# Maxout rows in the experts' order: y stored densely by GpSimd, plain loads, the first group turned behind the last product, the gate at the output, outputs scattered

## The chip, the cores and the metric

The kernel runs on one core of one Trainium2 chip. Its metric is the device time of one execution in microseconds (us): the median of three runs, 962.38 (962.09 to 963.81). The engines of a core work side by side and wait for each other on semaphores: TensorE (PE, with its weight loads as PEld), VectorE (DVE), ScalarE (ACT), GpSimd (POOL) and SyncE (SP), which here only starts DMAs.

## What is computed

Attention with sinks and a window over 4 x 768 positions and 8 heads gives x with 3072 rows of 512. Of the rest this is what matters:

```python
def _moe_ref(x, modality_id, w_gate, modality_bias, w1, w2):
    logits = x @ w_gate + modality_bias[modality_id]
    e_idx = np.argmax(logits, axis=1)
    ...
    gate_w = probs[np.arange(N), e_idx]
    for e in range(E):                       # 8 experts
        mask = e_idx == e
        h = np.maximum(x[mask] @ w1[e], 0.0)         # 512 -> 1024
        out[mask] = gate_w[mask, None] * (h @ w2[e])  # 1024 -> 512

def _moe2_ref(x, w1, w2, w3, w_out):
    h = np.maximum(np.maximum(x @ w1, x @ w2), x @ w3)   # 512 -> 768
    return h @ w_out                                     # 768 -> 512
```

The gate of a row is a positive number, so it may be applied to the row before the second part or to its output.

## The kernel before

Every float32 product of the two matrix parts is made of three products of halves (`hi` and `lo`, lines 606 to 608): an operand is rounded into `hi` by ScalarE, and VectorE subtracts to get `lo`.

The time falls into four stages. Up to about 203 us runs attention. While it ends, the rows are routed: GpSimd scatters the rows of x into `x_sorted`, where each expert has a stretch of its own (`CAP` rows), and tables of the tiles are made on VectorE. Then come the **pairs**: the 3072 rows fill 26 tiles of 128 rows, since three experts have rows (1567, 1497 and 8), and a tile belongs to one expert. Two tiles make a pair. Pair 0 is written out; the others run in a loop over pairs 1 to 15, whose body stands under a test of the number of tiles, which is known only on the chip (lines 693 to 695 for TensorE). In a pair TensorE makes the up products of two tiles, turns h (line 635) and the next x (601), and makes the down products; VectorE copies each result tile into `y` (1417), and ScalarE's queue stores it into `y_sorted`, with the tile's number as its place (982).

The last stage is the **groups**: 6 groups of 512 rows of the original order go through the maxout part. GpSimd gathers a group's rows from `y_sorted` into `yr` by `pos_out` (503); before group 0 it waits until all y are stored (497). VectorE multiplies by the gate (1487), TensorE turns the group (`turn_y`, 717), ScalarE and VectorE split it into `yT_hi` (1016) and `yT_lo` (1494). For each of six column blocks f of the weights, TensorE makes three maxout products into banks that alternate by f, VectorE takes the maxima (1515, 1518); then TensorE projects, ScalarE copies the result into `o_sb` (1037) and SyncE stores it. The maxout weights are split between the stages: `split_m` (905 on ScalarE, 1480 on VectorE), and `mo_hi`, `mo_lo`.

The order within an engine is the order of the code. Under `near` the whole program stands twice (for two forms of the mask); each engine runs one copy and at its end branches over the other (line 819 on TensorE).

## Time and profile before

| what | us |
|---|---|
| median of three runs | 962.38 (962.09 to 963.81) |
| span of the profiled execution | 960.66 |
| pairs in the loop | 243.56 to 538.14 |
| last down product's end to first maxout product | 538.14 to 556.26 |
| six groups, to the last product's end | 556.26 to 957.11 |
| TensorE matmul busy | 919.7 (96%) |
| VectorE, ScalarE, GpSimd busy | 391.3, 307.8, 96.1 |

Times within the trace count from the span's start. A program's span is a little under its device time. The busy shares are averages over stages of different kinds; the page's chain of waits names what ended last at each step.

### The profile page before, as it was taken

The numbers are of one execution on the slowest core, as the hardware profiler recorded it, in microseconds if no ns is written. First come the engines' busy times: TensorE is split into PE (matmuls) and PEld (weight loads), VectorE is DVE, ScalarE is ACT, GpSimd is POOL, SyncE is SP. The second block draws the span as 40 slices with busy tenths as digits, with TensorE's granted clock in tenths as the row PEclk, the third lists the DMA queues.
The fourth block names the chain that finished last, engine by engine and source line by source line (L and its number), as shares of the span: only waits on it lengthen the run. The fifth ranks groups of instructions, "written<-read, shape, count | busy, mean of one in ns | idle before, by whom it ended". The sixth has DMA issues, their size and how long they took to land.

```text
span 960.7 us, 15602 instructions
## 1 busy us (share of the span) xinstructions
PE 919.7 (96%) x5140; PEld 749.8 (78%) x5140; DVE 391.3 (41%) x1190; ACT 307.8 (32%) x759; POOL 96.1 (10%) x177
## 2 busy tenths in 40 slices
PE   5999999969999999999999499999999999999998
PEld 3787878744788888888888378888888888888886
DVE  6778778838322225422224653123124023132120
ACT  5777777733311114211113341211212112112111
POOL 3112222313000000000000310100100000000000
PEclk9999999989999999999999799999999999999999
DMA  4455664365611113311111220200200200000001
GB/s 141 156 189 186 224 220 147 117 220 194 212 44 44 44 44 131 131 42 38 41 44 44 81 73 1 77 12 1 87 0 11 77 0 11 34 1 23 23 0 47
DMA packets 32869, 77.01 MB, mean 80 GB/s; under 512 B 4400, under 2 KB 6448, under 8 KB 32816
## 3 DMA queue, kind: packets, MB, share of 16 engines
q1 hardware_dynamic: 21440, 48.50, 14.9%
q0 software_dynamic: 6080, 19.93, 6.8%
q10 hardware_dynamic: 5296, 7.92, 2.2%
q8 instruction: 28, 0.46, 0.2%
q14 instruction: 25, 0.20, 0.1%
HBM read 52.74 MB, written 23.59 MB: 79 GB/s over the span
## 4 chain that ended last, share of the span: by engine, by line
PE 73%; DMA 1%; POOL 0%; DVE 0%; issue 0%; ACT 0%; ACTq 0%; POOLq 0%
PE bank L606 23%; PE bank L608 23%; PE bank L607 23%; PE bank L635 2%; PE bank L717 1%; PE bank L601 1%; POOL yr L503 0%; DMA yr<-y_sorted,pos_out 0%; DMA y_sorted<-y 0%; DVE yT_lo L1494 0%; DVE y L1417 0%; DVE xT_lo L1399 0%; ACT yT_hi L1016 0%; ACT o_sb L1037 0%; DVE yr L1487 0%
## 5 line engine op out<-in xcount | busy, mean ns | idle before, releaser
L608 PE MATMUL bank<-yT_hi,m_lo 128*128 128x512 f32 x432 | 168.3, 390 | 0.0
L607 PE MATMUL bank<-yT_lo,m_hi_b 128*128 128x512 f32 x288 | 112.2, 389 | 0.0
L606 PE MATMUL bank<-yT_hi,m_hi_b 128*128 128x512 f32 x288 | 112.2, 389 | 0.0
L1515 DVE TENSOR_TENSOR b_sb<-bank,a_sb 128x512 f32<-128x512 f32 x36 | 24.9, 692 | 188.1 <-PE bank L608 188.1
L608 PEld LDWEIGHTS bank<-yT_hi,m_lo 128*128 128x128 f32 x432 | 81.1, 188 | 16.7
L1022 ACT ACTIVATE gT_hi<-g_sb 128x512 fp32r<-128x512 f32 x36 | 22.7, 632 | 200.1 <-DVE g_sb L1518 200.1
L606 PE MATMUL bank<-w_hi,xT_hi 128*128 128x512 f32 x192 | 76.3, 397 | 1.6 <-DVE xT_lo L1399 1.3
L606 PE MATMUL bank<-w_hi,hT_hi 128*128 128x512 f32 x192 | 75.9, 395 | 0.0
L608 PE MATMUL bank<-w_hi,xT_lo 128*128 128x512 f32 x192 | 75.1, 391 | 0.0
L607 PE MATMUL bank<-w_lo,xT_hi 128*128 128x512 f32 x192 | 74.9, 390 | 0.0
L608 PE MATMUL bank<-w_hi,hT_lo 128*128 128x512 f32 x192 | 74.8, 390 | 0.0
L607 PE MATMUL bank<-w_lo,hT_hi 128*128 128x512 f32 x192 | 74.8, 389 | 0.0
L1123 DVE CUSTOM_DVE_ANT_0 masked<-bank,masks 128x264 f32<-128x264 f32 (+1 forms) x192 | 67.1, 404 | 16.3 <-PE bank L528 16.0
L528 PE MATMUL bank<-kT,qT 64*128 64x264 f32 (+2 forms) x384 | 54.6, 405 | 10.5 <-DMA kT<-in_k_t 7.6
L607 PEld LDWEIGHTS bank<-yT_lo,m_hi_b 128*128 128x128 f32 x288 | 54.1, 188 | 11.2
L606 PEld LDWEIGHTS bank<-yT_hi,m_hi_b 128*128 128x128 f32 x288 | 54.1, 188 | 11.2
L606 PE MATMUL bank<-yT_hi,m_hi_a 128*128 128x512 f32 x144 | 56.2, 390 | 1.5 <-DVE yT_lo L1494 1.5
L606 PE MATMUL bank<-mo_hi,gT_hi 128*128 128x512 f32 x144 | 56.5, 392 | 0.0
L607 PE MATMUL bank<-mo_lo,gT_hi 128*128 128x512 f32 x144 | 56.1, 390 | 0.0
L608 PE MATMUL bank<-mo_hi,gT_lo 128*128 128x512 f32 x144 | 56.1, 390 | 0.0
L607 PE MATMUL bank<-yT_lo,m_hi_a 128*128 128x512 f32 x144 | 56.1, 389 | 0.0
L851 ACT ACTIVATE probs_a<-masked,row_min 128x264 f32<-128x264 f32 (+2 forms) x96 | 46.3, 484 | 30.0 <-DVE row_min L1123 29.9
(215 smaller groups left out, 1516.0 us busy)
## 6 DMA issues: line engine op xcount, KB each, us to landing
w_sb<-in_moe_w SPq DMA_DIRECT2D x6, 2048.0 KB, 10.1
xr<-x_sorted POOLq DMA_DIRECT2D x28, 256.0 KB, 3.0
y_sorted<-y ACTq DMA_DIRECT2D x26, 256.0 KB, 2.0
kT<-in_k_t SPq DMA_DIRECT2D x16, 400.0 KB, 7.4
qT<-in_q_t SPq DMA_DIRECT2D x16, 384.0 KB, 6.0
v_in<-in_v_p SPq DMA_DIRECT2D x16, 384.0 KB, 3.1
out<-o_sb SPq DMA_DIRECT2D x24, 256.0 KB, 2.0
m_sb<-in_moe_w SPq DMA_DIRECT2D x6, 768.0 KB
```

Source lines behind the costliest of these rows:

```text
L528: pe.matmul(bank[2 * (n % 2) + hd][:, 0:win_of(t)], qT[g % 2][rows, t * P:(t + 1) * P], kT[g % 2][rows, win_at(t):win_at(t) + win_of(t)], ...
L601: mm = pe.transpose(bank[3 + par][:, c * P:(c + 1) * P], xr[par][:, c * P:(c + 1) * P], ident[:, :])
L606: pe.matmul(psum, a_hi, b_hi, start=first, stop=False)
L607: pe.matmul(psum, a_hi, b_lo, start=False, stop=False)
L608: return pe.matmul(psum, a_lo, b_hi, start=False, stop=last)
L635: mm = pe.transpose(bank[(5, 1)[par] + n][:, c * P:(c + 1) * P], h[par][:, f * P:(f + 1) * P], ident[:, :])
L717: mm = pe.transpose(bank[Y_BANK[t]][:, c * P:(c + 1) * P], yr[par][:, t, c * P:(c + 1) * P], ident[:, :])
L851: last = act.activation(probs[n % 4][:, hd, 0:win_of(t)], masked[n % 2][:, hd, 0:win_of(t)], ACT.Exp, bias=row_min[:, n % 2, hd:hd + 1], s ...
L1022: act.activation(gT_hi[:, f, :], g_sb[:, f % 2, :], ACT.Copy).then_inc(gT_hi_made, 1)
L1123: dve.tensor_tensor_reduce(out=masked[n % 2][:, hd, 0:win_of(t)], in0=bank[2 * (n % 2) + hd][:, 0:win_of(t)], in1=masks[:, min(t, 2), 0:wi ...
L1515: dve.tensor_tensor(b_sb[:, f % 2, :], bank[b0 + 1][:, :], a_sb[:, f % 2, :], ALU.max).then_inc(b_kept, 1)
```

## The change

The y tiles are stored without gaps in the experts' order into `y_dense`: a tile's last rows, where it isn't full, are overwritten by the next tile, so each store waits for the one before. GpSimd's queue makes these stores, in place of ScalarE's. A group is then 512 rows that lie together, and SyncE loads it with one plain DMA; group 0 once 12 tiles are stored, the others when all are. TensorE turns group 0 right behind the last down product. The zeroing of the spare rows of `y_sorted` goes.

The gate and the original row of every token, the `marks`, are scattered into the same order by GpSimd, three of 24 scatters in each of pairs 1 to 8, and loaded back by row. The gate becomes the scale of ScalarE's copy into `o_sb`, VectorE's multiplication goes, and the outputs are scattered to their rows by GpSimd. The tables for this (`dense_order`, with `pos_out`) are made by VectorE in pair 1.

Pairs 1 to 11 run in a loop without a test; pairs 12 to 15 are written out, each nested in the test of the one before (`rest`). With 26 tiles pair 12 runs, and the test in front of pair 13 branches over what is written for 13 to 15.

On TensorE, at the end of the pairs, the order of before is this (the last three down products, the loop's branch, the turning of group 0, the first maxout product):

```order
L606 MATMUL bank0<-w2_hi,hT_hi1 128x512
L607 MATMUL bank0<-w2_lo,hT_hi1 128x512
L608 MATMUL bank0<-w2_hi,hT_lo1 128x512
L695 UNCONDITIONAL_BRANCH
L694 REGISTER_ALU
L694 COMPARE_AND_BRANCH
L717 MATMUL bank2<-ident,yr0 128x128 x4
L717 MATMUL bank3<-ident,yr0 128x128 x4
L717 MATMUL bank4<-ident,yr0 128x128 x4
L717 MATMUL bank1<-ident,yr0 128x128 x4
L759 UNCONDITIONAL_BRANCH
L759 ISA
```

And now, where the products are those of pair 15, which is written last and isn't run with 26 tiles:

```order
L646 MATMUL bank0<-w2_hi,hT_hi1 128x512
L647 MATMUL bank0<-w2_lo,hT_hi1 128x512
L648 MATMUL bank0<-w2_hi,hT_lo1 128x512
L747 UNCONDITIONAL_BRANCH
L811 TENSOR_LOAD n_tiles
L811 ISA x2
L769 MATMUL bank2<-ident,yr0 128x128 x4
L769 MATMUL bank3<-ident,yr0 128x128 x4
L769 MATMUL bank4<-ident,yr0 128x128 x4
L769 MATMUL bank1<-ident,yr0 128x128 x4
L813 UNCONDITIONAL_BRANCH
L813 ISA
```

What stands behind the last product is the same turning, behind a load of a count; in the program three more pairs lie between pair 12 and it.

On VectorE, ahead of the pair loop, before (the tables' last operations, then the splits of the first weights, then `xT_lo` of tile 2):

```order
L1435 TENSOR_SCALAR n_tiles<-pairs_i 128x1
L1437 TENSOR_SCALAR shift<-base 128x8
L1438 TENSOR_TENSOR moved<-onehots,shift 128x192
L1440 TENSOR_REDUCE pos_y<-moved 128x24
L1441 TENSOR_TENSOR pos_out<-pos_y,pos 128x24
L1277 TENSOR_TENSOR w1_lo<-w1_sb,w1_hi 128x1024 x4
L1449 TENSOR_TENSOR w2_lo<-w2_sb,w2_hi 128x1024 x4
L1399 TENSOR_TENSOR xT_lo0<-bank3,xT_hi0 128x512
```

And now, at the same place:

```order
L1491 TENSOR_SCALAR n_tiles<-pairs_i 128x1
L1492 TENSOR_SCALAR n_tiles<-pairs_i 128x1
L1493 TENSOR_SCALAR n_tiles<-pairs_i 128x1
L1333 TENSOR_TENSOR w1_lo<-w1_sb,w1_hi 128x1024 x4
L1455 TENSOR_TENSOR xT_lo0<-bank3,xT_hi0 128x512
L1504 TENSOR_TENSOR w2_lo<-w2_sb,w2_hi 128x1024 x4
```

The operations of `pos_out` have moved behind this, and `xT_lo0` stands ahead of `w2_lo`.

The diff, cut to its core (declarations, the bodies that only moved into `pair`, and the calls of `group` are left out):

```diff
+    FIRST_TILES = 12
+    SURE = NT // 2
...
-    y_sorted = nc.dram_tensor("y_sorted", (TMAX * P, DM), F32, kind="Internal").ap()
+    y_dense = nc.dram_tensor("y_dense", (N + P, DM), F32, kind="Internal").ap()
+    marks_sorted = nc.dram_tensor("marks_sorted", (N, 2), I32, kind="Internal").ap()
...
-            def store(g):
-                for t in range(GT):
-                    sp.wait_ge(o_kept, GT * g + t + 2)
-                    sp.dma_start(out[bass.ds((GT * g + t) * P, P), :], o_sb[:, t, :]).then_inc(out_stored, 16)
...
+            def load_y(g, par):
+                sp.dma_start(yr[par][:, :, :], y_dense[bass.ds(g * GN, GN), :].rearrange("(t p) d -> p t d", p=P)
+                             ).then_inc(gathered[par], 16)
+            sp.wait_ge(y_stored, 16 * FIRST_TILES)
+            load_y(0, 0)
+            stored = sp.value_load(n_tiles[0:1, 2:3], min_val=32, max_val=16 * TMAX)
+            sp.wait_ge(experts_done, 1)
+            sp.wait_ge(y_stored, stored)
+            load_y(1, 1)
+            for g in range(2, G):
+                sp.wait_ge(y_turned, GT * (g - 1))
+                load_y(g, g % 2)
...
-            pool.wait_ge(pos_out_ready, 1)
-            stored = pool.value_load(n_tiles[0:1, 2:3], min_val=33, max_val=16 * TMAX + 1)
-            with pool.Fori(1, TMAX // 2) as i:
...
+            def store_y(j, par, at, first=False):
+                pool.wait_ge(y_kept, j + 2)
+                if not first:
+                    pool.wait_ge(y_stored, 16 * j)
+                pool.dma_start(y_dense[bass.ds(at, P), :], y[par][:, :]).then_inc(y_stored, 16)
+            def store_pair(i):
+                for par in range(2):
+                    store_y(2 * i + par, par, pool.value_load(tab_i[0:1, 2, bass.ds(2 * i + par, 1)], min_val=0, max_val=N))
+            def scatter_marks(t):
+                pool.indirect_dma_start(
+                    out=marks_sorted[:, :], out_offset=bass.IndirectOffsetOnAxis(ap=pos_out[:, t:t + 1], axis=0),
+                    in_=marks[:, t, :], in_offset=None).then_inc(marks_scattered, 16)
+            def load_pair(i):
+                for par in range(2):
+                    pool.wait_ge(x_turned, 2 * i + par + 1)
+                    load_x(row_of(2 * i + 2 + par), par)
+            for par in range(2):
+                store_y(par, par, par * P, par == 0)
+            for i in range(1, SURE):
+                load_pair(i)
+                if i == 1:
+                    pool.wait_ge(marks_made, 1)
+                    pool.wait_ge(pos_out_ready, 1)
+                    pool.wait_ge(dense_ready, 1)
+                for t in range(3 * (i - 1), min(3 * i, NT)):
+                    scatter_marks(t)
+                store_pair(i)
+            pool.wait_ge(marks_scattered, 16 * NT)
+            pool.dma_start(marks_by_row[:, :, :], marks_sorted.rearrange("(t p) w -> p t w", p=P)).then_inc(marks_loaded, 16)
+            def rest(i):
                 with pool.If(nt > 2 * i):
-                    for par in range(2):
-                        pool.wait_ge(x_turned, 2 * i + par + 1)
-                        load_x(row_of(2 * i + 2 + par), par)
-            pool.wait_ge(y_stored, stored)
-            pool.sem_inc(results_there, 1)
-            pool.wait_ge(results_there, 1)
-            def gather(g, par):
+                    load_pair(i)
+                    store_pair(i)
+                    if i + 1 < TMAX // 2:
+                        rest(i + 1)
+            rest(SURE)
+            loaded = pool.value_load(n_tiles[0:1, 3:4], min_val=32, max_val=16 * (TMAX // 2 + 1))
+            pool.wait_ge(x_loaded[1], loaded)
+            pool.sem_inc(last_x_there, 1)
+            pool.wait_ge(marks_loaded, 16)
+            for g in range(G):
                 for t in range(GT):
+                    pool.wait_ge(o_kept, GT * g + t + 2)
                     pool.indirect_dma_start(
-                        out=yr[par][:, t, :], out_offset=None, in_=y_sorted[:, :],
-                        in_offset=bass.IndirectOffsetOnAxis(ap=pos_out[:, g * GT + t:g * GT + t + 1], axis=0)
-                    ).then_inc(gathered[par], 16)
-            gather(0, 0)
-            gather(1, 1)
-            for g in range(2, NT // GT):
-                pool.wait_ge(y_turned, GT * (g - 1))
-                gather(g, g % 2)
+                        out=out[:, :], out_offset=bass.IndirectOffsetOnAxis(ap=marks_by_row[:, g * GT + t, 1:2], axis=0),
+                        in_=o_sb[:, t, :], in_offset=None).then_inc(out_stored, 16)
+                pool.wait_ge(out_stored, 16 * GT * (g + 1))
+                pool.sem_inc(o_free, 1)
...
+                def pair(i):
+                    up(i, 0)
+                    up(i, 1)
+                    turn_h(i, 0)
+                    turn_h(i, 1)
+                    turn_x(i + 1, 0)
+                    pe.wait_ge(y_kept, 2 * i + 1)
+                    down(i, 0, 7)
+                    down(i, 1, 0)
+                def rest(i):
                     with pe.If(nt > 2 * i):
-                        up(i, 0)
-                        up(i, 1)
-                        turn_h(i, 0)
-                        turn_h(i, 1)
-                        turn_x(i + 1, 0)
-                        pe.wait_ge(y_kept, 2 * i + 1)
-                        down(i, 0, 7)
-                        down(i, 1, 0)
-                def turn_y(g, par, last_g):
+                        pair(i)
+                        if i + 1 < TMAX // 2:
+                            rest(i + 1)
+                with pe.Fori(1, SURE) as i:
+                    pair(i)
+                rest(SURE)
...
+                def turn_y(g, par, i, last_g):
+                    pe.wait_ge(gathered[par], 16 * (i + 1))
                     for t in range(GT):
-                        pe.wait_ge(gated, GT * g + t + 1)
+                        if last_g is None and Y_BANK[t] == 3:
+                            pe.wait_ge(xT_lo_made, turned)
...
+                turn_y(0, 0, 0, None)
...
-                def store_y(j, par):
-                    act.wait_ge(y_kept, j + 2)
-                    act.dma_start(y_sorted[bass.ds(j * P, P), :], y[par][:, :]).then_inc(y_stored, 16)
-                act.sem_inc(y_stored, 1)
-                act.wait_ge(y_zeroed, 32)
+                keep_xT(1, 0)
                 act.wait_ge(down_done, 2)
                 act.activation(y[0][:, :], bank[7][:, :], ACT.Copy).then_inc(y_kept, 1)
-                store_y(0, 0)
-                keep_xT(1, 0)
                 act.wait_ge(maxout_loaded, 128)
                 for f in range(2):
                     split_m(f)
                 act.wait_ge(down_done, 3)
                 act.activation(y[1][:, :], bank[0][:, :], ACT.Copy).then_inc(y_kept, 1)
-                store_y(1, 1)
...
+                        act.activation(o_sb[:, t, :], bank[t % 2][:, :], ACT.Copy,
+                                       scale=marks_by_row[:, bass.ds(GT * g + t, 1), 0:1].bitcast(F32).rearrange("p a b -> p (a b)")
+                                       ).then_inc(o_kept, 1)
+                keep_yT(0)
                 act.wait_ge(experts_done, 1)
-                for f in range(2, 4):
-                    split_m(f)
-                keep_yT(0)
-                for f in range(4, F3C):
+                for f in range(2, F3C):
                     split_m(f)
                 act.activation(mo_hi[:, :, :], mo_sb[:, :, :], ACT.Copy).then_inc(m_hi_made, 1)
+                act.wait_ge(marks_loaded, 16)
+                act.wait_ge(last_x_there, 1)
...
-                step(dve.tensor_scalar(shift[:, :], base[:, :], -1.0, None, ALU.mult))
-                step(dve.tensor_tensor(moved[:, :, :], onehots[:, :, :, :].rearrange("p b t e -> p (b t) e"),
-                                       shift[:, None, :].broadcast_to([P, NT, E]), ALU.mult))
-                step(dve.tensor_reduce(pos_y[:, :], moved[:, :, :], AX.X, ALU.add))
-                dve.tensor_tensor(pos_out[:, :], pos_y[:, :], pos[:, :], ALU.add).then_inc(pos_out_ready, 1)
+                step(dve.tensor_scalar(n_tiles[:, 2:3], pairs_i[:, :], 32.0, None, ALU.mult))
+                step(dve.tensor_scalar(n_tiles[:, 3:4], pairs_i[:, :], 16.0, 16.0, ALU.mult, ALU.add))
+                step(dve.tensor_scalar(n_tiles[:, 4:5], pairs_i[:, :], 2.0, 1.0, ALU.mult, ALU.add))
+                dve.sem_inc(ends_ready, 1)
                 split_first_w1()
                 dve.wait_ge(up_done, 5)
                 dve.sem_inc(w1_split, 1)
+                keep_xT(1, 0)
...
-                keep_xT(1, 0)
...
+                def dense_order():
+                    step(dve.tensor_tensor(less_t[:, :, :], less[:, :, :], cnt[:, None, :].broadcast_to([P, E, E]), ALU.mult))
+                    step(dve.tensor_reduce(c_start[:, :], less_t[:, :, :], AX.X, ALU.add))
+                    step(dve.tensor_tensor(shift[:, :], c_start[:, :], first_row[:, :], ALU.subtract))
...
+                    step(dve.tensor_copy(tab_i[:, 2, :], tab_f[:, 2, :]))
+                    step(dve.tensor_tensor(moved[:, :, :], onehots[:, :, :, :].rearrange("p b t e -> p (b t) e"),
...
+                    dve.tensor_tensor(pos_out[:, :], pos_y[:, :], pos[:, :], ALU.add).then_inc(pos_out_ready, 1)
+                    dve.sem_inc(dense_ready, 1)
...
+                    if between:
+                        between()
...
-                def scale_y(g, par, i):
-                    for t in range(GT):
-                        if t == 0:
-                            dve.wait_ge(gathered[par], 16 * GT * (i + 1))
-                        dve.tensor_scalar(yr[par][:, t, :], yr[par][:, t, :], gate[:, bass.ds(GT * g + t, 1)], None,
-                                          ALU.mult).then_inc(gated, 1)
...
+                pair(1, dense_order)
+                with dve.Fori(2, SURE) as i:
+                    pair(i)
+                split_m(0)
+                def rest(i):
+                    with dve.If(nt > 2 * i):
+                        pair(i)
+                        if i + 1 < TMAX // 2:
+                            rest(i + 1)
+                rest(SURE)
+                dve.sem_inc(experts_done, 1)
...
-                for f in range(4):
-                    split_m(f)
```

## Rows read from the trace of the kernel before

**Rows 1.** Windows: stretch, length, busy of PE, PEld, DVE, ACT, POOL; clock; DMA; GB/s.
```profile
243.00:538.00 295.00, 294.16 (x1440) 246.47 (x1440) 96.92 (x136) 68.35 (x113) 12.33 (x23) 1.00 0.20 67
...
540.00:542.00 2.00, 0.00 (x0) 0.00 (x0) 1.93 (x4) 0.65 (x2) 0.07 (x1) 0.67 0.31 114
554.00:555.00 1.00, 0.79 (x6) 0.56 (x4) 0.77 (x2) 0.74 (x3) 0.00 (x0) 0.83 0.86 197
```

**Rows 2.** Chain that ended last, from pairs to groups: start, length, what.
```profile
537.90 0.24 PE bank L608
...
538.16 0.70 DVE y L1417
...
539.04 2.02 DMA y_sorted<-y
...
541.93 1.52 POOL yr L503
...
547.31 3.55 DMA yr<-y_sorted,pos_out
...
556.26 0.50 PE bank L606
```

**Rows 3.** Timeline (start, length, instructions), turning of h in the last pair.
```profile
524.88 1.91 PE L635 MATMUL bank<-ident,h 128*128 128x128 f32 x16
...
525.51 2.07 ACT L977 ACTIVATE hT_hi<-bank 128x512 fp32r<-128x512 f32 x4 [0.52 <-PE bank L635]
526.14 2.49 DVE L1410 TENSOR_TENSOR hT_lo<-bank,hT_hi 128x512 fp32r<-128x512 f32 x4 [0.37 <-ACT hT_hi L977]
```

**Rows 4.** TensorE's branches by line: count, ns min/median/max, first and last start.
```profile
L694 PEldq COMPARE_BRANCH  x4: 86/218/219, 535.3 to 537.6; - x4
...
L759 PEldq COMPARE_BRANCH  x2: 76/146/216, 686.6 to 820.6; - x2
...
L819 PEldq COMPARE_BRANCH  x1: 3484/3484/3484, 952.9 to 952.9; - x1
```

**Rows 5.** Timeline, splits of the maxout weights and first product of f = 2.
```profile
541.35 3.23 ACT L905 ACTIVATE m_hi_b<-m_sb 128x512 fp32r<-128x512 f32 x6 [7.57 <-issue]
...
543.69 3.70 DVE L1480 TENSOR_TENSOR m_lo<-m_sb,m_hi_b 128x512 fp32r<-128x512 f32 x6
...
561.24 3.36 DVE L1505 TENSOR_TENSOR mo_lo<-mo_sb,mo_hi 128x3072 fp32r<-128x3072 f32 x1 [0.48 <-ACT mo_hi L1046]
...
572.73 0.39 PE L606 MATMUL bank<-yT_hi,m_hi_b 128*128 128x512 f32 x1
```

**Rows 6.** Timeline ahead of the pair loop.
```profile
229.76 1.18 POOL L477 DMA_DIRECT2D xr<-x_sorted  x2 [4.53 <-DMA x_sorted<-x_rows,pos]
...
231.65 0.17 DVE L1437 TENSOR_SCALAR shift<-base 128x8 f32<-128x8 f32 x1
...
232.84 4.63 DVE L1277 TENSOR_TENSOR w_lo<-w_sb,w_hi 128x1024 fp32r<-128x1024 f32 x4
...
235.67 0.35 ACTq L982 DMA_DIRECT2D y_sorted<-y  x1
...
237.72 4.63 DVE L1449 TENSOR_TENSOR w_lo<-w_sb,w_hi 128x1024 fp32r<-128x1024 f32 x4 [0.26 <-DVE w_lo L1277]
...
238.85 0.60 ACT L968 ACTIVATE xT_hi<-bank 128x512 fp32r<-128x512 f32 x1 [3.21 <-PE bank L601]
...
242.51 0.69 DVE L1399 TENSOR_TENSOR xT_lo<-bank,xT_hi 128x512 fp32r<-128x512 f32 x1 [0.15 <-DVEq L1452]
...
243.56 0.47 PE L606 MATMUL bank<-w_hi,xT_hi 128*128 128x512 f32 x1 [1.31 <-DVE xT_lo L1399]
```

**Rows 7.** The page's DMA issues: count, KB each, median us from issue to landing.
```profile
xr<-x_sorted POOLq DMA_DIRECT2D x28, 256.0 KB, 3.0
...
out<-o_sb SPq DMA_DIRECT2D x24, 256.0 KB, 2.0
```

**Rows 8.** GpSimd's scatters of x rows by line, columns as in rows 4.
```profile
L452 POOL DMA_INDIRECT x_sorted<-x_rows,pos x24: 956/960/1169, 92.3 to 224.1; - x24
```

More of the change, by code:

```diff
@@ L51, in build_program @@
     GN = GT * P
+    FIRST_TILES = 12
+    SURE = NT // 2
+    assert FIRST_TILES * P - E * (P - 1) >= GN and FIRST_TILES <= 2 * SURE
     G = NT // GT
@@ L69, in build_program @@
         pos_out = sb(ctx, "pos_out", [P, NT], I32)
-        gate = sb(ctx, "gate", [P, NT])
-        tab_i = sb(ctx, "tab_i", [P, 2, TW], I32)
+        marks = sb(ctx, "marks", [P, NT, 2], I32)
+        marks_by_row = sb(ctx, "marks_by_row", [P, NT, 2], I32)
+        tab_i = sb(ctx, "tab_i", [P, 3, TW], I32)
         rank_i = sb(ctx, "rank_i", [P, E], I32)
-        n_tiles = sb(ctx, "n_tiles", [P, 3], I32)
+        n_tiles = sb(ctx, "n_tiles", [P, 5], I32)
         pairs_i = sb(ctx, "pairs_i", [P, 1], I32)
@@ L110, in build_program @@
         expert_no = sb(one, "expert_no", [P, E])
-        first_row = sb(one, "first_row", [P, E])
         logits = sb(one, "logits", [P, QT, E])
@@ L189, in build_program @@
         tm_c = sb(one, "tm_c", [P, TW, E])
-        tab_f = sb(one, "tab_f", [P, 2, TW])
+        tab_f = sb(one, "tab_f", [P, 3, TW])
+        c_start = sb(one, "c_start", [P, E])
         rank16 = sb(one, "rank16", [P, E])
@@ L219, in build_program @@
         mo_hi = sb(three, "mo_hi", [P, F3C, DM], F32R)
-        yr = [sb(three, f"yr{i}", [P, GT, DM]) for i in range(2)]
+        yr1 = sb(three, "yr1", [P, GT, DM])
         yT_hi = sb(three, "yT_hi", [P, KC, GN], F32R)
@@ L228, in build_program @@
         o_sb = sb(three, "o_sb", [P, GT, DM])
+        spare_d = sb(three, "spare_d", [P, SPARE_D])
+        yr = [sb(three, "yr0", [P, GT, DM]), yr1]
         three.close()
@@ L332, in _ @@
             between += halves(mo_sb, rows(m_wout), F3C, maxout_loaded)
-            for c in range(2):
-                at = slice((NT + c * (TMAX - NT) // 2) * P, (NT + (c + 1) * (TMAX - NT) // 2) * P)
-                between.append((y_sorted[at, :].rearrange("(t p) d -> p t d", p=P),
-                                zeros[:, None, :].broadcast_to([P, (TMAX - NT) // 2, DM]), y_zeroed))
             assert len(between) <= PAIRS - 2
@@ L437, in _ @@
             pool.sem_inc(consts_made, 1)
+            pool.iota(marks[:, :, 1], pattern=[[P, NT]], base=0, channel_multiplier=1).then_inc(marks_made, 1)
             def spread_sinks(n):
@@ L1203, in choose_gate @@
                 step(dve.tensor_scalar(gsum[:, :], gsum[:, :], 1e-9, None, ALU.add))
-                step(dve.reciprocal(gate[:, b * QT:(b + 1) * QT], gsum[:, :]))
+                step(dve.reciprocal(marks[:, b * QT:(b + 1) * QT, 0].bitcast(F32), gsum[:, :]))
             def choose(b):
@@ new lines, in pair @@
+                def pair(i, between=None):
+                    flag_1 = first_of(2 * i + 1)
+                    split_w1(2 * i + 1, flag_1, lambda: keep_xT(i, 1))
+                    split_w2(2 * i, first_of(2 * i))
+                    keep_h(i, 0)
+                    keep_h(i, 1)
+                    keep_hT(i, 0)
+                    keep_hT(i, 1)
+                    keep_xT(i + 1, 0)
+                    split_w1(2 * i + 2, first_of(2 * i + 2))
+                    split_w2(2 * i + 1, flag_1)
+                    if between:
+                        between()
+                    keep_y(i, 0, 7)
+                    keep_y(i, 1, 0)
@@ L1495, in keep_yT @@
                                           yT_hi[:, :, at].bitcast(F32), ALU.subtract).then_inc(yT_lo_made, 1)
-                for f in range(4):
-                    split_m(f)
-                scale_y(0, 0, 0)
                 keep_yT(0)
-                for f in range(4, F3C):
+                for f in range(1, F3C):
                     split_m(f)
@@ L1505, in tail, with group @@
                 dve.tensor_tensor(mo_lo[:, :, :], mo_sb[:, :, :], mo_hi[:, :, :].bitcast(F32), ALU.subtract).then_inc(m_lo_made, 1)
-                def group(g, par, i, last=False):
+                def group(g, last=False):
                     for f in range(F3C):
@@ L1521, in group @@
                                           ).then_inc(gT_lo_made, 1)
-                        if f == F3C - 3 and not last:
-                            scale_y(g + 1, 1 - par, i + par)
                     if not last:
                         keep_yT(g + 1)
-                with dve.Fori(0, G // 2 - 1) as i:
-                    group(2 * i, 0, i)
-                    group(2 * i + 1, 1, i)
-                group(G - 2, 0, G // 2 - 1)
-                group(G - 1, 1, G // 2 - 1, last=True)
+                with dve.Fori(0, G - 1) as g:
+                    group(g)
+                group(G - 1, last=True)
             with dve.If(near > 0):
```

94 lines of the change are left out of this document (43 added, 51 removed).

## Prediction

> **What bounds the kernel now.** I read the windows first, then the chain of waits across the seam between the two halves of the tail, then the timeline on both sides of it. From 243 to 538 us, the pair loop, TensorE is busy 294.16 of 295 us at full clock, while VectorE, ScalarE and GpSimd are busy for a third of it or less [rows 1]. So in the pairs only TensorE's own instructions cost time. The maxout groups behind it look alike on the page. The chain shows the one place where another resource sets the end: the last down product ends at 538.14 (537.90 + 0.24) and the first maxout product starts at 556.26. In the **18.12 us** between, the last y is copied, stored (2.02), gathered by GpSimd (from 541.93, the last gather with its landing 3.55), scaled, turned and split, each step released by the one before [rows 2]. Two smaller places are costed in parts 2 and 3: TensorE waits before the pair loop for VectorE's `xT_lo`, and behind ScalarE's last copy stands only the store.
>
> **Part 1: the seam.** The store, the gathers and the scaling leave the path: group 0 is now rows 0 to 511 in the experts' order, stored after 12 tiles and loaded many pairs ahead by SyncE. Left are 16 transposes, ScalarE's four `yT_hi` and VectorE's four `yT_lo`. The nearest row for that sequence is the turning of `h`, which has the same four banks and shapes: TensorE starts at 524.88, ScalarE 0.63 later, VectorE 1.26 later, and VectorE's four take 2.49 [rows 3]. The first product waits for all four, so it comes 1.26 + 2.49 = 3.75 us after the first transpose. If TensorE goes straight on at 538.14, that is 538.14 + 3.75 = **541.9**.
>
> It doesn't quite, I think. The loop over pairs 1 to 15, whose body was skipped for 13 to 15, has become a loop over 1 to 11 and four nested pairs written out. After pair 12, TensorE tests the count and jumps forward over three unrolled pairs (790 instructions, counted in the built program) to code that it hasn't run. The trace of before has TensorE branches of three kinds [rows 4]: those of the pair loop, 218 ns in the median; that of the group loop, 216 ns at most, which goes back over some 1,250 instructions that had been run; and one, L819, forward to code not run, 3484 ns. The new jump is like the third in kind and like the second in length. I take the third, 3.48 us. TensorE's sequencer runs ahead of its array: before, it takes the loop's branch at 535.3, while the last product ends at 538.14 [rows 2, 4]. So the jump lasts from 535.3 to 538.8. Some 0.7 us of register loads and waits follow in front of the transposes (my allowance, two to three branches' worth), and these start at 539.5. Restart: 539.5 + 3.75 = 543.25, rounded up to **543.4** for the hand-overs. Gain of the seam: 556.26 - 543.4 = **12.9 us**; without a jump that costs, 14.4.
>
> VectorE jumps too, over 202 instructions, right behind its last y copy (538.16). A stall of 3.48 would end at 541.6; its `yT_lo` would start at 540.8 otherwise, so this is worth 0 to 0.8 us. I take 0, since the distance is a sixth of the group loop's. ScalarE had been idle for 7.57 us when it began on `m` at 541.35 [rows 5], so its jump starts near 533.8 and 3.48 us of it are hidden.
>
> The Trainium skill, page "Runtime: NRT & Kernel Launch", section "Instruction fetch mechanics", says that a taken branch whose target isn't in the current two-page window forces a fetch before execution goes on, with 256 instructions to a page. By that rule TensorE's 790 stall and VectorE's 202 may not, which is the sum as I make it. But the row of 216 ns for 1,250 instructions back speaks against a window of two pages, and the same section gives TensorE room for 2,048 instructions; by that figure the target could be there already, which is the first rival.
>
> **What is late next.** VectorE and ScalarE now split most of `m` behind the turning: VectorE 15 pieces at 3.70/6 each, 9.3, then `mo_lo` 3.36, then two maxima, 1.4: 14.0 us. Before, the third column block (f = 2), the first to reuse banks, started at 572.73, 16.47 behind the first product [rows 2, 5]. 14.0 fits with 2.4 to spare. ScalarE's 12 pieces at 3.23/6 and `mo_hi` (it takes no longer than `mo_lo`) are about 10 us, ahead of VectorE.
>
> **Part 2: the start of the pairs.** TensorE's first pair product waits for `xT_lo`, which stands on VectorE behind `w2_lo` (237.72, 4.63) [rows 6]. The change puts it ahead of `w2_lo`, and moves the four operations of `pos_out` (from 231.65 to 232.84, 1.2 us) into pair 1, against two new small ones. `w1_lo` then ends some 0.8 earlier, at 236.7, and `xT_lo` follows `xT_hi` (238.85 + 0.60 = 239.45), so it is done at about 240.2 instead of 243.2. TensorE had been idle for 1.31 in front of its first product there [rows 6], and this goes whole: **-1.3 us** (bounds -1.3 and 0). `w2_lo` now ends near 244.9; it is first needed half a pair on, near 257. The twelve operations of `dense_order`, some 4 us, stand on VectorE in pair 1, ahead of copies that wait for TensorE, and VectorE is idle two thirds of a pair.
>
> **Part 3: the end.** The last output store by SyncE takes 2.0 us to land [rows 7]. It becomes an indirect store by GpSimd: the nearest row with all of it is the last gather of the seam, 3.55 from issue to landing [rows 2]: **+1.5**. Below: only the issue differs, 0.96 [rows 8] against 0.35 for a plain one on ScalarE's queue [rows 6], +0.6. Above: 0.96 and the wait for the last of the x scatters to land, 4.53 [rows 6], 5.5 - 2.0 = +3.5.
>
> **Part 4: what lies beside.** GpSimd takes over the 26 y stores, each waiting for the one before; 24 scatters of the marks (0.96 each, three a pair); and the x loads queue behind them. In a pair it issues two loads, three scatters (2.9) and two stores; the second store waits for the first's 2 us and the last y of its pair. So the next x loads go out about 2 us into the next pair and land 3.0 later [rows 7]. That x is turned right behind `h` (524.88 + 1.91 in the last pair [rows 3]), which is 13.1 us into a pair: twelve pairs fill 243.56 to 538.14, 24.5 us each. So 8 us of cover; if it went, TensorE would wait for whatever is over. The gate as a scale in the output copy, SyncE's plain 1 MB loads a group ahead and the dropped zeroing are hidden by TensorE: 0 each.
>
> **Sum.** -12.9 - 1.3 + 1.5 = **-12.7 us**. The profiled execution spans 960.66, the median of the runs is 962.38; the 1.7 between them isn't touched, so 962.38 - 12.7 = **949.7** (a profile of 948.0).
>
> **Rivals.**
> (B) The jump costs TensorE what its other branches cost, 0.2 us. For: the 216 ns over 1,250 instructions. Against: that code had been run. Restart 541.9: 962.38 - 14.4 - 1.3 + 1.5 = **948.2**.
> (C) The clock falls in the new gap. Before, TensorE stopped at 538.14 and the granted clock was 0.67 of full in 540 to 542; it worked again from about 551.4, and in 554 to 555 the clock was 0.83, so some 3 us passed at half speed [rows 1]. Now TensorE has two short gaps with transposes between. If the clock falls there, 3 us at 1.2 instead of 2.4 GHz lose 1.5: **951.2**. For: the gaps together are 4 to 5 us. Against: each is only some 2.
> (T) The end at its upper bound, 3.5 for 1.5: **951.7**.
> (D) The change doesn't do what it says: group 0 is in fact late, since its rows wait for the last stores. Then 0.7 us of copy, a store (2.02), a load (3.0) and some 1.5 of issues stand in front of the 3.75: restart at 549.1, a gain of 7.2 for 12.9: **955.4**. Against: the load waits for 12 tiles alone, which are there in pair 6.
> (E) Slower: GpSimd's one queue becomes the bound of the pair. It starves TensorE if the x loads go out later than 10.2 us into the pair (13.1 - 3.0), 8 us later than I reckon; from there each further us costs 1 us in each of 11 pairs. 1.2 more in a pair eats the gain, 1.4 more gives 962.4 - 12.7 + 15.4 = **965.1**. For: five waits a pair in one queue. Against: GpSimd is busy 12.33 of the pairs' 295 us [rows 1], and the scatters add some 23.
>
> **How the numbers follow.** Forecast 0.50, B 0.18, C 0.18, T 0.06, D 0.03, E 0.05. The range has to hold forecast, B, C and T with their bounds: at the low end B with the tail at +0.6, 947.3; at the high end the forecast with the start's gain void (951.0) or C with VectorE's stall (952.0), and half a us more for what the allowances leave open: **947.4 to 952.5**. What a measurement of this kernel can tell from no change is about 0.2%, 1.9 us. Faster by more: all but E, 0.95. E at a price of 1.0 to 1.3 us a pair ends within it, 0.02, and above that slower, 0.03.
>
> **What would show it.** First maxout product 5.3 us behind the last down product (3.8 if B, and then no branch of 3 us near 535); granted clock 1.00 in the 6 us after it (C if near a half); no idle time before the first pair product; the pairs' pace as before; last landing 3.5 us behind its issue. The prediction is wrong if a wait for `xr` stands in the pairs, if VectorE's splits hold up f = 2 of group 0, or if the pace of the groups changes.

## The result and the profile after

The changed kernel takes **951.41 us** (median of four runs, 950.54 to 952.68) where the kernel before, on the same chips, takes 963.10 (962.09 to 964.51). The ratio is 0.988, with an interval of 0.9865 to 0.9894: 11.7 us less. Forecast were 949.7, in a range of 947.4 to 952.5. Measured again beside the last experiments, it was 951.65 against 963.44 (0.9877, 0.9861 to 0.9892).

The profiled execution spans 951.15 us. It is the slowest of the four, so its parts add up to less gain than the medians. Part by part, from the two profiles (a product's time is its start; the second profile of the changed kernel is that of the later measurement):

| part | before | after | after, again | change | forecast |
|---|---|---|---|---|---|
| first product of the pair loop at | 243.56 | 242.12 | 241.55 | -1.4, -2.0 | -1.3 |
| from there to the last down product | 294.17 | 294.59 | 293.96 | +0.4, -0.2 | 0 |
| last down product's end to first maxout product | 18.12 | 5.55 | 5.71 | -12.6, -12.4 | -12.9 |
| groups, first to last product | 400.44 | 400.49 | 400.51 | 0 | 0 |
| last product to the span's end | 3.95 | 8.01 | 8.03 | **+4.1** | +1.5 |
| span | 960.66 | 951.15 | 950.15 | -9.5, -10.5 | -12.7 |

The seam came out nearly as reckoned; the end cost 2.6 us more than reckoned. The two profiles don't show all of the medians' 11.7. The first row varies enough for the rest: over the profiles of the changed kernel and its variants the first pair product stands anywhere from 239.7 to 242.3. Before has one profile, 243.56, so how much of that row the change brings beyond the 1.3 us of idle time can't be told.

The chain of waits over the seam of the changed kernel (start, length, what) answers [rows 2]:

```profile
536.86 0.24 PE bank L648
...
537.20 2.80 issue
...
540.11 2.49 DVE yT_lo L1570 x4
...
542.65 0.50 PE bank L646
```

Store, gather and scaling are gone. Between the last product and VectorE's `yT_lo` stands "issue": time in which the engine waited for nothing that the profile shows. The instructions by line show what it was (ns min/median/max, first and last start; L747 is TensorE's test in front of a written-out pair, L1556 VectorE's, L1563 VectorE's first instruction behind its jump):

```profile
L747 PEldq COMPARE_BRANCH  x2: 77/1931/3785, 508.6 to 534.2; - x2
...
L1556 DVEq COMPARE_BRANCH  x2: 43/53/63, 512.9 to 537.1; - x2
...
L1563 DVEq EVENT_SEMAPHORE  x1: 21/21/21, 540.0 to 540.0; - x1
```

The test in front of pair 12 isn't taken and costs 77 ns; the one in front of pair 13 is taken and holds TensorE for 3785 ns from 534.2, like L819 of [rows 4]. And VectorE, whose taken branch stands at 537.1, starts nothing behind it until 540.0, 2.9 us later (its last y copy, already queued, runs until 537.82). The timeline has the turning in the same place:

```profile
538.67 1.96 PE L769 MATMUL bank<-ident,yr 128*128 128x128 f32 x16 [1.58 <-issue]
...
539.36 2.06 ACT L1070 ACTIVATE yT_hi<-bank 128x512 fp32r<-128x512 f32 x4 [6.61 <-PE bank L769]
540.11 2.48 DVE L1570 TENSOR_TENSOR yT_lo<-bank,yT_hi 128x512 fp32r<-128x512 f32 x4 [2.29 <-ACT yT_hi L1070]
```

The steps of 0.69, 0.75 and 2.48 us are close to those of [rows 3], 0.63, 0.63 and 2.49. At the end, the timeline and then, by line, the closing instructions of GpSimd (L554 is its wait for the stores to land; with the DRAIN of L64 each engine's program ends):

```profile
943.56 0.69 ACT L1091 ACTIVATE o_sb<-bank,marks_by_row 128x512 f32<-128x512 f32 x1 [3.39 <-PE bank L648]
944.52 0.97 POOL L550 DMA_INDIRECT out<-o_sb,marks_by_row  x1 [3.11 <-ACT o_sb L1091]
```
```profile
L554 POOLq EVENT_SEMAPHORE  x6: 17/17/17, 613.8 to 947.3; - x6
...
L64 POOLq DRAIN  x1: 3584/3584/3584, 947.3 to 947.3; - x1
```

The last store has landed at 947.3, 2.7 us behind its issue. Then GpSimd drains for 3.58 us, and all engines wait for it; the DRAINs of the other four took 0.07 to 0.77 us here. In the kernel before, GpSimd's DRAIN stood at 741 us, beside the groups, and cost nothing (the first line is its last gather):

```profile
745.41 0.95 POOL L503 DMA_INDIRECT yr<-y_sorted,pos_out  x1 [0.30 <-issue]
```
```profile
L59 POOLq DRAIN  x1: 11641/11641/11641, 741.4 to 741.4; - x1
```

### The profile page after: what moved, and what is told of

It is laid out like the page before. It is cut to its first block, busy times and chain, and to the rows that moved or that the text cites. A ratio compares the mean times of both kernels' runs of the same rounds, so it can differ in the third digit from the quotient of the medians.

```text
span 951.1 us, 15323 instructions
## 1 busy us (share of the span) xinstructions
PE 918.1 (97%) x5140; PEld 748.1 (79%) x5140; DVE 383.8 (40%) x1176; ACT 309.8 (33%) x759; POOL 136.8 (14%) x228
## 4 chain that ended last, share of the span: by engine, by line
PE 91%; DMA 4%; DVE 2%; issue 1%; POOL 1%; ACT 0%; POOLq 0%; DVEq 0%
PE bank L646 23%; PE bank L648 23%; PE bank L647 23%; PE bank L568 5%; PE bank L615 4%; PE bank L582 4%; PE bank L590 2%; PE bank L675 2%; PE bank L703 2%; DMA xr<-x_sorted 2%; PE bank L641 1%; PE bank L603 1%; PE bank L712 1%; PE bank L769 1%; DMA x_sorted<-x_rows,pos 1%
## 5 line engine op out<-in xcount | busy, mean ns | idle before, releaser
L550 POOL DMA_INDIRECT out<-o_sb,marks_by_row x24 | 23.3, 972 | 382.8 <-ACT o_sb L1091 328.0
```

The source lines that it names most:

```text
L550: pool.indirect_dma_start(out=out[:, :], out_offset=bass.IndirectOffsetOnAxis(ap=marks_by_row[:, g * GT + t, 1:2], axis=0), in_=o_sb[:, t, ...
```

## The experiments

All edits are made to the changed kernel. Gaps are from the last down product's end to the first maxout product, 5.55 us there. Where no median is given, a kernel was run once. The start alone moves such a time by up to 2.6 us, so the readings go by the traces. Times not named below: 950.07 us with VectorE's work ahead of its jump, 950.60 with both, 949.28 with SyncE's wait, 947.36 without the scatter at the end, 956.60 with the marks scattered twice, 951.05 with the x loads first.

### Which of the two jumps counts

**TensorE's transposes ahead of its jump.**

```diff
+                def rest(i):
+                    with pe.If(nt < 2 * i + 1):
+                        turn_y(0, 0, 0, None)
                     with pe.If(nt > 2 * i):
                         pair(i)
                         if i + 1 < TMAX // 2:
                             rest(i + 1)
+                        else:
+                            turn_y(0, 0, 0, None)
...
-                turn_y(0, 0, 0, None)
```

> Only TensorE's order at the end of the pairs is changed: the transposes of group 0 stand in the fall-through of a test right behind each pair that can be the last, ahead of the jump. In the changed kernel the gap from the last down product to the first maxout product was 5.55 us, TensorE's branch 3.785 us, and VectorE's branch at 537.14 was followed by nothing until 540.00. Theory (both engines stall in their jumps, and the two stalls lie beside each other): the transposes start 0.1 us behind the last product, but VectorE is back only 2.9 us behind it, so the gap is 5.4: at most 0.2 us shorter. Rival (only TensorE stalls, VectorE merely waited for ScalarE): the gap is 3.8 to 4.2, 1.4 to 1.7 us off the time.

**VectorE's work ahead of its jump**, in the same manner (`experts_done`, `keep_yT(0)`, the splits of m and `mo_lo` in front of each test).

> Only VectorE's order is changed: its four yT_lo of group 0, the splits of the maxout weights and mo_lo stand in the fall-through, ahead of VectorE's jump. Theory (both stall) and rival (only TensorE stalls): the gap stays at 5.5 us, since the transposes still start 1.6 us behind the last product; VectorE's first yT_lo waits for ScalarE alone. If VectorE's stall were the only one that counts, the gap would be below 5.

**Both.**

> TensorE's and VectorE's orders are both changed, as in the two kernels before. Theory (two stalls side by side, each covering the other): the gap falls to 3.8 to 4.2 us, 1.4 to 1.7 us off the time, though each change alone gives nothing. Rival (only TensorE stalls): the same gap as with TensorE's change alone. Second rival (code that runs for the first time is slow wherever it stands): the gap stays above 5.

Measured gaps: 5.62, 5.18 and 3.63 us. Each edit alone gives nothing or little (of the 0.4 with VectorE's edit, 0.2 is a shorter branch of TensorE in that execution, 3.54 us), both together give 1.9. The start of the last down product and of the first maxout product, with both:

```profile
536.39 0.39 PE L648 MATMUL bank<-w_hi,hT_lo 128*128 128x512 f32 x1
...
540.42 0.50 PE L646 MATMUL bank<-yT_hi,m_hi_a 128*128 128x512 f32 x1 [1.90 <-DVE yT_lo L1561]
```

By line, with TensorE's edit alone (L803 is its test, L1565 VectorE's first instruction behind its jump):

```profile
L803 PEldq COMPARE_BRANCH  x2: 73/1924/3774, 507.6 to 535.2; - x2
...
L1565 DVEq EVENT_SEMAPHORE  x1: 21/21/21, 538.8 to 538.8; - x1
```

TensorE's jump still takes 3.77 us, but from 535.2, with the transposes already queued in front. They start at 535.67, right behind the last product. VectorE is back only at 538.8, 2.9 us behind its last y copy, and the first product waits for it. So the stalls lie side by side, and the theory of two stalls holds. The rival that the code is slow wherever it stands falls with the third kernel, whose clock stayed up as well (the first 4 us behind its gap; length, busy, clock):

```profile
540.42:544.40 3.98, 3.98 (x17) 3.30 (x18) 3.98 (x7) 3.98 (x9) 0.00 (x0) 1.00 0.44 123
```

With TensorE's edit alone the time was 952.97 us, longer than the changed kernel's, because the groups took 401.97 us: the granted clock stood at half in the first 3.2 us behind the gap (window: length, busy, clock):

```profile
541.40:544.60 3.20, 3.14 (x7) 2.48 (x8) 3.20 (x7) 3.20 (x7) 0.00 (x0) 0.50 0.80 220
```

That is the rival of the falling clock, at its price (1.5 us); below it comes back.

**A shorter jump.**

```diff
-                        if i + 1 < TMAX // 2:
+                        if i + 1 < SURE + 2:
                             rest(i + 1)
...                                              # the same for the other engines
```

> The nested pairs end at pair 13, so the jump behind pair 12 goes over one pair that isn't run (TensorE 263 instructions, VectorE 67) in place of three (790 and 202). It leaves out the code for counts over 28 tiles, which this input hasn't. Theory A (any forward jump to code not yet run stalls): TensorE's branch takes 3.4 to 3.8 us and the gap between products stays at 5.4 to 5.6. Theory B (the code just ahead is in the engine already, as far as a page or two): the branch takes 0.2, VectorE is back at once, and the gap is 3.8 to 4.1, 1.5 to 1.8 us off.

The gap was 3.63. The time, 950.29 us, shows little of it, since the clock fell behind the gap and the groups took 402.09. By line, the same instructions as above:

```profile
L747 PEldq COMPARE_BRANCH  x2: 77/211/345, 506.5 to 532.1; - x2
...
L1556 DVEq COMPARE_BRANCH  x2: 43/53/63, 510.8 to 535.1; - x2
...
L1563 DVEq EVENT_SEMAPHORE  x1: 21/21/21, 535.6 to 535.6; - x1
```

TensorE's taken branch costs 0.345 us over 263 instructions and 3.4 to 3.8 over 790; VectorE, which branched at 535.1, is back after some 0.6 us over 67 instructions, and needs 2.9 to 3.2 over 202 in the kernels with the long jump. So a forward branch to code that hasn't run doesn't stall by itself; how far ahead that code lies decides, and theory B holds. Distance alone doesn't stall either: TensorE's branch over 1,250 instructions back, to code that had run, took 216 ns [rows 4]. Where between these distances the stall begins wasn't tried, and it needn't be the same for the two engines. The Trainium skill, page "Runtime: NRT & Kernel Launch", section "Instruction fetch mechanics", says that a branch out of the window of two pages of 256 instructions forces a fetch. TensorE's two forward jumps agree with it. VectorE's stall over 202 instructions, nearer than one such page, and TensorE's 216 ns over 1,250 instructions back, much further than two, don't.

### What makes the end late

**SyncE waits for the last stores, GpSimd doesn't.**

```diff
+            sp.wait_ge(out_stored, 16 * NT)      # at the end of SyncE's program
...
-                pool.wait_ge(out_stored, 16 * GT * (g + 1))
-                pool.sem_inc(o_free, 1)
+                if g + 1 < G:
+                    pool.wait_ge(out_stored, 16 * GT * (g + 1))
+                    pool.sem_inc(o_free, 1)
```

> GpSimd no longer waits for the last four output stores; SyncE waits for them. In the changed kernel the last store landed at 947.25, and GpSimd's closing DRAIN took from 947.33 to 950.91, which is what ended last. Theory A (the DRAIN takes its 3.6 us from when GpSimd has nothing more to issue, whatever is in flight): it starts at about 945.5 and ends 949.1, and last product to span end falls from 7.97 to about 6.1. Theory B (it can begin only when GpSimd's stores have landed, and takes 3.6 behind that): about 8.0 as before.

From last product to end it took 6.18 us. The timeline's last store, and the DRAIN by line:

```profile
942.84 0.97 POOL L551 DMA_INDIRECT out<-o_sb,marks_by_row  x1 [3.11 <-ACT o_sb L1093]
```
```profile
L64 POOLq DRAIN  x1: 4794/4794/4794, 942.6 to 942.6; - x1
```

The DRAIN now begins while the store's issue still stands before it, and ends at 947.4: 3.6 us behind the issue's end (943.81), where the changed kernel's ended 5.4 behind. Theory A holds for these scatters: the DRAIN takes 3.6 us from the engine's last work or wait on, whether the stores are in flight or not. The kernel before shows that this isn't its length everywhere: there it ended at 753.0, 6.7 us behind the issue of the last gather.

**No scatter at the end.**

> SyncE stores the last group's four output tiles plainly, 512 rows in the experts' order, so that these rows stand in the wrong places; GpSimd ends a group earlier. Everything else is as in the changed kernel. It prices the scatter at the end. Theory (GpSimd as the last engine costs 4.0 us, 0.7 of it in the longer landing and 3.3 in its DRAIN): last product to span end is 3.9 to 4.2 in place of 8.0. Rival (the end is late for another cause, ScalarE's copy with a scale or the jump over the other form's code): 6 or more.

Last product to end: 3.69 us. So the scatter by GpSimd, with its DRAIN, costs 4.3 us at the end, all of the +4.1 and a little more; ScalarE's scale and the jumps at the program's end are still there and cost nothing. GpSimd's DRAIN now lies beside the groups:

```profile
L64 POOLq DRAIN  x1: 3257/3257/3257, 881.2 to 881.2; - x1
```

### Is it the early group that brings the gain

```diff
+            stored = sp.value_load(n_tiles[0:1, 2:3], min_val=32, max_val=16 * TMAX)
             sp.wait_ge(y_stored, 16 * FIRST_TILES)
+            sp.wait_ge(y_stored, stored)
             load_y(0, 0)
-            stored = sp.value_load(n_tiles[0:1, 2:3], min_val=32, max_val=16 * TMAX)
             sp.wait_ge(experts_done, 1)
-            sp.wait_ge(y_stored, stored)
```

> SyncE loads group 0 only when every y tile is stored, not after 12. Everything else is as in the changed kernel. Theory (the gain of the seam is that group 0 waits for no store or load): behind the last product come the last y copy (0.7), the last two stores one after the other (0.55 and 2 each), a load of 1 MB (some 3 to 5) and 3.75 of turning and splitting: a gap of 11 to 13 us in place of 5.55, plus up to 1.5 for a clock that falls while TensorE idles. Rival (the plain load and the dense store alone bring the gain): the gap stays under 8.

963.73 us, no faster than the kernel before (962.96 beside it): the gap is 15.6 us, more than forecast and far from the rival's 8, and the groups take 402.16. The chain in it, and a window of it:

```profile
538.22 3.06 DMA y_dense<-y
...
541.35 5.54 DMA yr<-y_dense
...
546.93 3.69 PE bank L769 x16
...
551.27 0.70 DVE yT_lo L1570
```
```profile
545.00:552.00 7.00, 3.68 (x16) 3.28 (x16) 2.80 (x5) 3.15 (x6) 0.00 (x0) 0.50 0.67 217
```

The last store took 3.06 us and the load of 1 MB 5.54, both longer than forecast, and the transposes take 3.69 us for 1.96, since the clock is at half. Still the gap is 2.5 us shorter than the 18.1 of the kernel before. So of the seam's 12.6 us, the plain load, the dense stores and the dropped scaling together give some 2.5, and the other 10 come from this: group 0 waits for no tile of the last pairs. In this kernel the 2.5 are used up by the end (4.1) and the clock (1.7).

### How near GpSimd's queue is to being the bound

```diff
                 for t in range(3 * (i - 1), min(3 * i, NT)):
                     scatter_marks(t)
+                    scatter_marks(t, marks_spare)
...                                              # and the wait for all scatters counts twice as many
```

> Every scatter of marks is issued twice (the second into a spare tensor), so GpSimd's queue holds six scatters in each of pairs 1 to 8 ahead of its y stores and, behind these, the next x loads: some 3 us more of its time per pair. Theory (8 us of cover in each pair): the pairs' pace doesn't change, the pairs take 294.6 us within 0.3 as in the changed kernel, waits in pair 1 apart. Rival (the queue is close to being the bound): TensorE waits for x in pairs 2 to 9, up to 3 us in each, 10 to 24 us in all.

The pairs took 298.89 us: 4.9 more than in the second profile of the changed kernel. It is one wait (the table of waits: engine, line, releaser, total, times, longest):

```profile
PE bank L643 <- DMA xr<-x_sorted: 3.1, 1, 3.1
```

It stands in pair 2, and the pair behind it lasts 26.08 us for 24.47, with the clock low after the idle time; the other pairs keep 24.47 us. So both theories are right in part. In most pairs there is cover: in the changed kernel the x loads go out at 294.89 and that x is turned at 305.23, with 2.9 us to land, 7.4 us of slack where 8 were reckoned. In pair 2, behind the first scatters, they go out at 274.39 for a turn at 280.76: 3.5 us. There the rival was half as far away as forecast.

**The x loads of pair 1 ahead of the second y store.**

```diff
-            for par in range(2):
-                store_y(par, par, par * P, par == 0)
+            store_y(0, 0, 0, True)
+            load_pair(1)
+            store_y(1, 1, P)
...                                              # load_pair(1) goes from the loop
```

> GpSimd issues the two x loads of pair 1 ahead of the second y store, which waits for the first. In the changed kernel the first y store took 6.06 us to land, beside the two weight loads, so the x load went out at 248.48 instead of 240.14 and landed at 256.2, and the turning of h and x in pair 1 left 2.69 us between two products where the other pairs have 2.10. Theory (that 0.59 is the queue's order): pair 1 shows 2.10, and the pairs as a whole take about 294.0 us in place of 294.59. Rival (the weight loads delay x whatever its place): 2.4 or more.

Pair 1 showed 2.11 us, the pairs 293.93. But without the edit the kernel with SyncE's wait shows 2.10, and the changed kernel's second profile 2.14 with 293.96. The 0.59 us was of one execution, in which the first y store took 6.06 us and the x load 7.69 beside the weight loads. This tells nothing of the queue's order.

### A version from these

Both orders ahead of the jumps, SyncE's wait and the x loads first, in one:

> TensorE's and VectorE's work for group 0 ahead of their jumps, the x loads of pair 1 ahead of the second y store, and SyncE waiting for the last outputs, all in one. Theory (the three places are apart and add): gap 4.0 from product to product in place of 5.95, pair 1 without its 0.59, last product to end 6.2 in place of 8.0, so 4.3 us less than the changed kernel: 947.1 where that has 951.4, with 1.6 more in a run whose clock falls. Rival (one place hides another): less than 3 us.

948.05 us (947.64 to 949.42; ratio to before 0.9846, 0.9832 to 0.9859): 3.6 less than the changed kernel's 951.65 beside it, where 4.3 were forecast. Gap 3.63 and end 6.18 are as forecast or better, so these two places add; the 0.59 of pair 1 was no gain to be had. The profile has the clock at 0.57 for the first 4 us of the groups:

```profile
537.70:541.70 4.00, 3.99 (x11) 3.12 (x12) 4.00 (x7) 4.00 (x9) 0.00 (x0) 0.57 0.36 128
```

**Six products of no use in the gap.**

```diff
                         turn_y(0, 0, 0, None)
+                        pe.wait_ge(m_hi_made, 2)
+                        for _ in range(6):
+                            pe.matmul(bank[6][:, :], m_hi(0, 0)[:, 0, :], m_hi(0, 1).rearrange(...), start=True, stop=True)
```

> The version above, with six products of no use (into a bank that is overwritten later) between the transposes of group 0 and its first product, where TensorE is idle for 1.9 us. Theory (the clock falls in some executions because TensorE idles there): the clock is 1.00 behind the seam, the groups take 400.5 us in every profile, the slowest of the runs falls, and the gap stays 4.0. Rival (the products cost what they take): the gap grows to 4.5 or more and the time by as much.

**946.92 us** (946.56 to 947.39; 0.983, 0.9816 to 0.9843), the best of all. TensorE's jump by line, the window of the gap, and the first 4 us behind it:

```profile
L810 PEldq COMPARE_BRANCH  x2: 73/1890/3707, 506.1 to 534.6; - x2
```
```profile
535.80:538.70 2.90, 1.69 (x9) 1.08 (x7) 2.90 (x6) 2.90 (x7) 0.55 (x1) 1.00 0.24 93
...
538.74:542.70 3.96, 3.96 (x18) 3.27 (x18) 3.96 (x8) 3.96 (x9) 0.00 (x0) 1.00 0.52 177
```

The clock is 1.00 and the groups take 400.46 us. The rival is nearly right as well: the gap grew to 4.38 (forecast were 4.5 or more), since TensorE's jump (3.71 us) begins some 0.8 us later, counted from the last down product, and now ends last. So 1.6 were gained and 0.75 given back in the profiles; the medians are 1.1 apart. That the products keep the clock up in every execution is not shown, since one profile was taken.

**The changed kernel again.**

> The changed kernel once more, beside the two versions below. Its profile had the granted clock at 1.00 behind the seam; in four of the other kernels, of gaps between 4.0 and 16 us, the clock stood at half for 3.4 us there and the groups took 402.1 us in place of 400.5. Theory (that fall comes in some executions and not in others, in this kernel too): its times lie within a range of about 2 us, 950.5 to 953, some 1.6 apart where the clock fell. Rival (it depends on the kernel's order alone): they lie within 1 us but for the start, which differs by up to 2 us from run to run.

950.71 to 951.90, and a profile without the fall (1.00 from 541.6 to 545.6). The times lie within 1.2 us of each other and don't fall into two groups; whether the clock fell in some of them isn't seen, and the mean clock of each run (0.994 or 0.995) can't tell, since profiles without the fall have 0.992 to 0.996. But the other kernels speak against the rival that the order alone decides. Four of them have the seam of the changed kernel: in the profile with the marks scattered twice the clock fell (gap 5.67), in the other three it didn't. And the kernel with both orders changed kept its clock, where the combined version, with the same seam, lost it. The gaps of the kernels with a fall were 3.6 to 15.6 us; the 4.0 in the expectation was wrong.

## Why the prediction was right, point by point

**The seam** (-12.9; measured -12.6). Its steps stand in the trace one by one: TensorE's jump as a forward jump to code not run (3.48 reckoned, 3.79 measured), 0.7 us of loads behind it, 3.75 from the first transpose to the first product (538.67 to 542.65 is 3.98). The reason I gave, that the code hadn't been run, was not enough: the shorter jump to code not run cost 0.345. The choice of the third row was right, but the reason was only half of it.

**VectorE's jump** (taken at 0, bounds 0 and 0.8). This step was wrong, and it cost little. VectorE stalled for 2.9 us, but it was back at 540.00, when ScalarE's first split ended at 539.98: 0.1 lost. In the second profile it lost 0.7 (`yT_lo` from 539.08, ScalarE's split done at 538.38), so the bounds held. Without TensorE's stall it is worth 2.0 (5.62 with TensorE's edit alone, 3.63 with both). So the first rival (B, 948.2) had no way to come true: without TensorE's stall VectorE's would have set nearly the same time. The prediction weighed VectorE's stall only behind TensorE's, where little of it shows, and left it out of B, where it would have stood alone. Of two such stalls the longer counts.

**The start** (-1.3; -1.4 for the first product). The idle time is gone, as [rows 6] said: `xT_lo` is done at 240.60, and TensorE has no wait before the first product. This term stands on one profile of before.

**The end** (+1.5; measured +4.1, over my upper bound of 3.5). This is the mis-sized term. The scatter's own part was close to the lower bound: it landed 2.7 us behind its issue, where I took 3.55. What I left out is that GpSimd becomes the engine that ends last, and that its DRAIN of 3.58 us then stands on the path. The trace of before has a row of it, GpSimd's DRAIN of 11.64 us at 741 us, which the prediction put at nothing without a word, since it was hidden there.

**The groups and pairs** (0; 0.0 and within 0.4). The cover that I named held: the splits of m were in time for f = 2 in every kernel whose clock stayed up, with 400.4 to 400.5 us for the groups. One of the prediction's own signs of being wrong showed once: TensorE waited 0.4 us for `xr` in pair 1 of the first profile, and not in the second.

**The clock** (C, 0.18). It didn't fall in the changed kernel's two profiles, but it did in five of the variants, at about the price forecast (1.5 to 1.7 us).

**The sum.** The measured 951.4 lies 1.7 over the forecast's 949.7. By the parts of the two profiles the change is worth 9.5 to 10.5 us and not 12.7, and from 962.38 that gives 951.9 to 952.9, at the range's upper end of 952.5 or beyond it; the profiled run itself took 952.68. The median is lower by differences between runs that weren't reckoned, such as those of the start. That it lies within the range, with the end beyond its bound, is in part luck.

## What to carry to other kernels

When work moves to another engine at the very end, look up what that engine does when it stops, not only what the moved operation costs. Two engines that stall at the same place are a maximum: a repair of one shows little until the other is repaired too, and only a kernel with both tells. Put what is urgent in the fall-through of a test, ahead of a long jump; a jump that is taken then lies beside work that other engines have to do anyway.

## What the runs showed of the hardware

A taken forward branch cost TensorE 0.345 us over 263 instructions and 3.4 to 3.8 over 790; VectorE came back after some 0.6 us over 67 and after 2.9 to 3.2 over 202. GpSimd's DRAIN took 3.58 us in every kernel where GpSimd itself waited for the last scatters of the output, and 3.26 where SyncE stored the last group. Where SyncE did the waiting, it ended 3.6 us behind the last scatter's issue, and in the kernel before 6.7 us behind that of the last gather. And the granted clock behind a gap of the same 3.63 us stayed at 1.00 in one kernel (both orders ahead of the jumps) and fell to half for some 3.4 us in two others (the short jump, and the combined version); behind the seam of the changed kernel, gaps of 5.5 to 5.9 us, it fell in one of six profiles. What decides that stays open; with products in the gap it didn't fall in the one profile taken.
